# An mLSTM and two mixers in one kernel: gate rows prepared chunk by chunk

**Profiler page.** One profiled execution on the slowest core, in us unless ns is written; L12 is line 12 of the kernel. 1 busy time (PEld: TensorE's weight loads), 2 busy tenths in 40 slices (PEclk: granted clock), 3 DMA queues, 4 the chain that ended last, 5 costly groups with the idle time before them and its releaser, 6 DMA issues.

```text
span 367.0 us, 6131 instructions
## 1 busy us (share of the span) xinstructions
PE 358.5 (98%) x2339; PEld 347.4 (95%) x2339; DVE 194.4 (53%) x423; ACT 152.4 (42%) x323; POOL 129.2 (35%) x128
## 2 busy tenths in 40 slices
PE   8899999999999999999999999999999999999996
PEld 3788898999999999999999999999999999999996
DVE  7878764555343352144951686447934784431321
ACT  4678798889573232011341244505305302320310
POOL 6248878988988000010035300734414100000000
PEclk9999999999999999999999999999999999999999
DMA  7968999862434000003032100614051101001001
GB/s 155 249 178 227 239 297 280 208 192 55 147 99 138 20 0 0 20 28 121 1 109 71 56 0 8 226 54 162 2 161 38 36 2 54 0 20 36 1 18 38
DMA packets 18753, 34.36 MB, mean 94 GB/s; under 512 B 2637, under 2 KB 7893, under 8 KB 18725
## 3 DMA queue, kind: packets, MB, share of 16 engines
q1 hardware_dynamic: 17652, 32.40, 31.4%
q0 software_dynamic: 352, 1.31, 1.3%
q10 hardware_dynamic: 720, 0.27, 0.3%
HBM read 29.35 MB, written 4.62 MB: 93 GB/s over the span
## 4 chain that ended last, share of the span: by engine, by line
PE 90%; DVE 4%; ACT 3%; issue 2%; DMA 1%; ACTq 0%; DVEq 0%
PE ps L722 32%; PE ps L699 25%; PE ps L582 5%; PE ps L702 4%; PE ps L701 4%; PE ps L658 3%; PE ps L831 3%; PE ps L636 3%; PE ps L558 2%; PE ps L675 2%; PE ps L567 2%; PE ps L592 2%; PE ps L807 1%; PE ps L538 1%; PE ps L555 1%
## 5 line engine op out<-in xcount | busy, mean ns | idle before, releaser
L1015 ACT ACTIVATE h_hi<-ps 128x384 fp32r<-128x384 f32 x88 | 43.2, 491 | 117.9 <-PE ps L702 117.8
L1262 DVE SCALAR_TENSOR_TENSOR h_lo<-ps,h_hi 128x384 fp32r<-128x384 f32 x88 | 48.8, 555 | 54.5 <-ACT h_hi L1015 54.1
L1268 DVE TENSOR_TENSOR xt<-ps,xt 128x320 f32<-128x320 f32 x24 | 11.8, 490 | 65.6 <-PE ps L722 65.6
L722 PE MATMUL ps<-ch_hi,h_hi 128*128 128x320 f32 x144 | 45.1, 313 | 0.0
L722 PE MATMUL ps<-ch_hi,h_lo 128*128 128x320 f32 x144 | 44.5, 309 | 0.0
L722 PE MATMUL ps<-ch_lo,h_hi 128*128 128x320 f32 x144 | 44.5, 309 | 0.0
L722 PE MATMUL ps<-m_hi,h_hi 128*128 128x320 f32 x120 | 37.3, 311 | 0.0
L722 PE MATMUL ps<-m_hi,h_lo 128*128 128x320 f32 x120 | 37.1, 309 | 0.0
L722 PE MATMUL ps<-m_lo,h_hi 128*128 128x320 f32 x120 | 37.1, 309 | 0.0
L699 PE MATMUL ps<-uT_hi,ch_hi 128*128 128x384 f32 x96 | 32.5, 338 | 0.3 <-DVE xt L1444 0.3
L699 PE MATMUL ps<-uT_lo,ch_hi 128*128 128x384 f32 x96 | 32.1, 335 | 0.0
(11 more groups left out here) (165 smaller groups left out, 867.8 us busy)
## 6 DMA issues: line engine op xcount, KB each, us to landing
ch_raw<-in_ch SPq DMA_DIRECT2D x11, 384.0 KB, 6.2
vk<-in_vk SPq DMA_DIRECT2D x12, 328.0 KB, 4.9
raw<-in_kq SPq DMA_DIRECT2D x16, 240.0 KB, 3.6
m_raw<-in_m SPq DMA_DIRECT2D x11, 320.0 KB, 4.5
kq<-in_kq SPq DMA_DIRECT2D x16, 192.0 KB, 5.5
og<-in_o SPq DMA_DIRECT2D x12, 160.0 KB, 5.2
x_scratch<-xt SPq DMA_DIRECT2D x12, 160.0 KB, 2.2
out<-xt SPq DMA_DIRECT2D x12, 160.0 KB, 1.8
```

The costliest lines, as they stand in the source:

```text
L722: mm = pe.matmul(bank, h[hx][:, f, i * P:(i + 1) * P], w[wx][:, f], start=(f == 0 and hx == 0 and wx == 0), stop=(f == FCH[k] - 1 and hx = ...
L1015: act.activation(h[0][:, f], h_bank(k, f), ACT.Relu).then_inc(hhi_done, 1)
L1262: dve.scalar_tensor_tensor(out=h[1][:, f], in0=h_bank(k, f), scalar=0.0, in1=f32(h[0][:, f]), op0=ALU.max, op1=ALU.subtract).then_inc(hlo_ ...
L1268: dve.tensor_tensor(xt[:, tile], o_bank(n), xt[:, tile], ALU.add).then_inc(o_done, 1)
```

**Timings so far.**

| what | value |
|---|---|
| time, median of 3 runs (lowest to highest) | 369.07 us (368.69 to 369.14) |
| profiled execution: its own time, span | 368.92 us, 367.0 us |
| busy in the span: PE, DVE, ACT, POOL | 358.5, 194.4, 152.4, 129.2 us |
| granted TensorE clock, mean | 0.999 |
| PE busy in 10 to 15, 15 to 20, 20 to 25 us | 4.05, 4.45, 4.78 us |
| PE busy in 60 to 65, 70 to 80, 80 to 90 us | 4.19, 10.00, 10.00 us |
| DVE busy in 10 to 15, 15 to 20, 20 to 25 us | 4.76, 3.53, 4.72 us |
| ACT busy in 30 to 35, 35 to 40, 60 to 65 us | 4.83, 4.89, 4.95 us |
| POOL busy in 60 to 65, 90 to 100 us | 4.98, 9.92 us |
| chain that ended last, by engine | PE 90%, DVE 4%, ACT 3%, issue 2%, DMA 1% |

**Reference program.**

```python
def _attn_ref(q, k, v, i_gate, f_gate, o_gate):
    for t in range(S):
        m_new = np.maximum(f_gate[:, :, t] + m, i_gate[:, :, t])
        f_stab = np.exp(f_gate[:, :, t] + m - m_new)
        i_stab = np.exp(i_gate[:, :, t] - m_new)
        m = m_new
        C = f_stab * C + i_stab * np.einsum('bhd,bhe->bhde', vt, kt)
        n = f_stab * n + i_stab * kt
        h_tilde = np.einsum('bhde,bhe->bhd', C, qt)
        denom = np.maximum(np.abs(nq), 1.0)
        y[:, :, t] = sigmoid(o_gate[:, :, t]) * h_tilde / denom

def _moe_ref(x, w_tok1, w_tok2, w_ch1, w_ch2):     # d_tok 256, d_ch 1536
    h = np.maximum(xt @ w_tok1, 0.0) @ w_tok2
    u = x + h.transpose(0, 2, 1)
    return u + np.maximum(u @ w_ch1, 0.0) @ w_ch2

def _moe2_ref(x, w_ch1, w_ch2):
    u = x + np.real(np.fft.fft(np.fft.fft(x, axis=1), axis=2))
    un = (u - mean(u)) / np.sqrt(var(u) + 1e-06)
    return u + np.maximum(un @ w_ch1, 0.0) @ w_ch2
```

**Patch.**

- The first element's gate rows are made in five parts: chunks 0, 1, 2 and 3 one by one, then chunks 4 and 5 together. A part has eight steps instead of nine or ten: A and b are written into one tile `g_ab` (rows 0 and 64), ScalarE casts both into the high rows with one copy (two for the first part), and VectorE subtracts straight from it.
- The gates are loaded in three pieces (128, 128, 512 columns) between the first loads of keys and values; the small constants change queue and order, and GpSimd does other clears than before.
- ScalarE takes the exponential of an odd group of the first element (`weigh(n + 1)`) right behind that of the even one, with the operands of the next chunk (`spread`) next to it, ahead of tanh and casts.
- The second element's low rows are subtracted in thirds, behind groups 8, 9 and 10.
- Four warm-up matmuls instead of seven.

```diff
 NEG = -1.0e30
-WARM_UP = 7
+WARM_UP = 4
 Y_SPARE = 384
...
 FBASE = [sum(FCH[:k]) for k in range(2 * NBLK)]
-GATE_PARTS = [(0, 2 * CH), (2 * CH, 4 * CH), (4 * CH, S)]
-PART_OF = [0, 0, 1, 1, 2, 2]
+GATE_PARTS = [(c * CH, (c + 1) * CH) for c in range(4)] + [(4 * CH, S)]
+PART_OF = [0, 1, 2, 3, 4, 4]
+HI_ROWS = 64 + GR
 SP_PIECES = {2: (2,), 3: (3,), 4: (4, 5), 5: (6, 7, 8), 6: (9, 10), 7: (11, 12), 8: (13, 14)}
-GATE_AT = {1: (0,), 2: (1, 2), 3: (3, 4, 5), 4: (6,), 5: (7, 8)}
-SPLIT_AT = {2: (0,), 3: (1,), 4: (2,), 5: (3,), 6: (4,), 7: (5,), 8: (6,), 9: (7,), 11: (8,), 12: (9,), 13: (10,),
+GATE_AT = {1: range(8), 3: (14, 15), 5: (22, 23)}
+GATE_FIRST = {2: range(8, 14), 4: range(19, 22)}
+SPLIT_AT = {3: (0, 1), 5: (2, 3), 7: (4, 5), 9: (6, 7), 11: (8,), 12: (9,), 13: (10,),
             14: (11, 12, 13), 15: (14,), 16: (15,), 17: (16, 17), 18: (18,)}
...
     g_f, g_i = g_fi[:, 0], g_fi[:, 1]
-    g_m, g_A = [at(f"g_{n}", R_H + 26624 + 3072 * j, [GR, S]) for j, n in enumerate("mA")]
-    g_ah = at("g_ah", R_H + 20480 + 3072 * 4, [GR, S], F32R)
-    g_bh = at("g_bh", R_X1 + 6144, [GR, S], F32R)
+    g_m, g_x = [at(f"g_{n}", R_H + 26624 + 3072 * j, [GR, S]) for j, n in enumerate("mx")]
+    g_ab = at("g_ab", R_H + 20480 + 3072 * 4, [P, S])
     g_reset = at("g_reset", R_X1 + 3072, [GR, S])
...
         def _(sp):
-            sp.dma_start(g_fi[:, :, 0:2 * CH], a["fi"][:, :, 0:2 * CH]).then_inc(ld_gates, 16)
-            sp.dma_start(g_fi[:, :, 2 * CH:S], a["fi"][:, :, 2 * CH:S]).then_inc(ld_gates2, 16)
+            def load_gates(n):
+                cols = (slice(0, CH), slice(CH, 2 * CH), slice(2 * CH, S))[n]
+                sp.dma_start(g_fi[:, :, cols], a["fi"][:, :, cols]).then_inc(ld_gates[n], 16)
...
+            load_gates(0)
             load_qk(0)
+            load_gates(1)
             load_kv(0)
+            load_qk(1)
+            load_gates(2)
+            sp.dma_start(sel_raw[:, :, :].rearrange("p g m -> p (g m)"), a["sel"]).then_inc(ld_sel, 16)
             load_o(0)
-            load_qk(1)
             load_kv(1)
...
             load_o(1)
+            sp.dma_start(turned_rows[:, :], a["turned"]).then_inc(ld_rows, 16)
             load_piece(sp, 0)
...
         def _(act):
+            act.dma_start(roles[:, :], a["roles"]).then_inc(ld_roles, 16)
             act.dma_start(ident[:, :], a["ident"]).then_inc(ld_const, 16)
-            act.dma_start(roles[:, :], a["roles"]).then_inc(ld_const, 16)
             act.dma_start(mask_raw[:, :], a["mask"]).then_inc(ld_const, 16)
-            act.dma_start(turned_rows[:, :], a["turned"]).then_inc(ld_rows, 16)
-            act.dma_start(sel_raw[:, :, :].rearrange("p g m -> p (g m)"), a["sel"]).then_inc(ld_sel, 16)
-            act.wait_ge(ld_const, 48)
-            def pattern(t):
+            act.wait_ge(ld_roles, 16)
+            def pattern_r(t):
                 act.activation(R[:, t], roles[:, 0:4].unsqueeze(2).to_broadcast([P, 4, CH]),
-                               ACT.Copy).then_inc(rl_ready, 1)
+                               ACT.Copy).then_inc(rl_ready[t], 1)
+            def pattern_l(t):
                 act.activation(L[:, t], roles[:, 4:6].unsqueeze(2).to_broadcast([P, 2, CH]),
-                               ACT.Copy).then_inc(rl_ready, 1)
+                               ACT.Copy).then_inc(rl_ready[t], 1)
...
             def gates_hi(part):
                 cols = slice(*GATE_PARTS[part])
-                if part == 0:
-                    act.wait_ge(ab_zero, 2)
-                act.wait_ge(gate_step, gates_at(part, 4))
-                act.activation(AB[0][0:H, cols], g_A[0:H, cols], ACT.Copy).then_inc(ah_done, 1)
-            def sources_hi(part):
-                cols = slice(*GATE_PARTS[part])
-                act.wait_ge(gate_step, gates_at(part, 7))
-                act.activation(AB[0][64:64 + H, cols], f32(g_bh[0:H, cols]), ACT.Copy).then_inc(ab_hi, 1)
+                act.wait_ge(gate_step, gates_at(part, 5))
+                act.activation(AB[0][0:HI_ROWS, cols], g_ab[0:HI_ROWS, cols], ACT.Copy).then_inc(ab_hi, 1)
...
                 if cc < 2:
-                    act.wait_ge(rl_ready, 2 * cc + 2)
-                act.wait_ge(gate_step, gates_at(PART_OF[c], 8) if b == 0 else GATES)
-                act.wait_ge(ab_hi, PART_OF[c] + 1 if b == 0 else len(GATE_PARTS) + 2)
+                    act.wait_ge(rl_ready[cc], 2)
+                act.wait_ge(gate_step, gates_at(PART_OF[c], 7) if b == 0 else GATES + 2 * min(c // 2 + 1, 3))
                 if cc >= 2:
...
-            def attend(n):
-                cc, g = n // 2, n % 2
+            def weigh(n):
                 act.wait_ge(logw_done, n + 1)
...
                                    ACT.Copy).then_inc(mask_done, 1)
+            def attend(n):
+                cc, g = n // 2, n % 2
+                if g == 0 or n > NG // 2:
+                    weigh(n)
                 if g == 0 and 1 <= cc < NC:
                     decay(cc)
+                    if 2 < n < 10:
+                        spread(cc + 1)
+                    weigh(n + 1)
+                    if n == 2:
+                        gates_hi(2)
+                    if n in (2, 10):
+                        spread(cc + 1)
                 if n == 0:
+                    pattern_r(1)
+                    weigh(1)
+                    gates_hi(1)
+                if n == 1:
+                    spread(1)
                     select()
-                if n == 0:
                     gate(0)
-                if n == 1:
-                    gates_hi(1)
-                if n == 2:
-                    sources_hi(1)
                 if n == 5:
-                    gates_hi(2)
-                if n == 6:
-                    sources_hi(2)
+                    gates_hi(4)
                 if n == 7:
-                    act.activation(g_ah[32:32 + H, :], g_A[32:32 + H, :], ACT.Copy).then_inc(ah_done, 1)
-                    act.activation(AB[1][0:H, :], g_A[32:32 + H, :], ACT.Copy).then_inc(ab_hi, 1)
-                    act.activation(AB[1][64:64 + H, :], f32(g_bh[32:32 + H, :]), ACT.Copy).then_inc(ab_hi, 1)
+                    act.activation(AB[1][0:HI_ROWS, :], g_ab[0:HI_ROWS, :], ACT.Copy).then_inc(ab_hi, 1)
                 if n == 9:
-                    act.activation(g_ea[32:32 + H, :], g_A[32:32 + H, :], ACT.Exp).then_inc(ea_ready, 1)
-                if g == 0 and cc >= 1:
+                    act.activation(g_ea[32:32 + H, :], g_ab[32:32 + H, :], ACT.Exp).then_inc(ea_ready, 1)
+                if g == 1 and 1 <= cc < NC or g == 0 and cc >= NC:
                     gate(cc)
-                    if cc + 1 < NCC:
-                        spread(cc + 1)
-                if g == 0 and 2 <= cc <= NC:
+                if g == 0 and NC <= cc < NCC - 1:
+                    spread(cc + 1)
+                if g == 1 and 2 <= cc < NC or g == 0 and cc == NC:
                     result_hi(cc - 2)
...
                         split_hi(m)
+                if n == 3:
+                    gates_hi(3)
...
-            pattern(0)
-            gates_hi(0)
+            pattern_r(0)
+            pattern_l(0)
+            act.wait_ge(ld_const, 32)
             act.activation(identr[:, :], ident[:, :], ACT.Copy).then_inc(const_ready, 1)
             act.activation(mask[:, :], mask_raw[:, :], ACT.Copy).then_inc(const_ready, 1)
-            sources_hi(0)
+            pattern_l(1)
+            first = slice(*GATE_PARTS[0])
+            act.wait_ge(gate_step, gates_at(0, 4))
+            act.activation(AB[0][0:64, first], g_ab[0:64, first], ACT.Copy).then_inc(ab_hi, 1)
+            act.wait_ge(gate_step, gates_at(0, 5))
+            act.activation(AB[0][64:HI_ROWS, first], g_ab[64:HI_ROWS, first], ACT.Copy).then_inc(ab_hi, 1)
             spread(0)
-            pattern(1)
-            spread(1)
             for n in range(NG // 2):
...
             dve.memset(W[0][:, :, :].rearrange("p a b -> p (a b)"), 1.0).then_inc(warm_ready, 1)
-            dve.memset(kq[:, 0].rearrange("p r a t -> p (r a t)"), 0.0).then_inc(clear[0], 1)
+            dve.memset(kq[:, 1].rearrange("p r a t -> p (r a t)"), 0.0).then_inc(clear[1], 1)
             dve.memset(eps[:, :], 1e-6)
-            dve.wait_ge(ld_gates, 16)
...
                 if step == 0:
+                    if part < 3:
+                        dve.wait_ge(ld_gates[part], 16)
                     dve.tensor_tensor_scan(g_m[:, cols], g_f[:, cols], g_i[:, cols],
...
                                            ALU.add, ALU.max).then_inc(gate_step, 1)
+                elif step == 1:
+                    ready(0)
+                    dve.tensor_tensor(g_x[:, lag], g_f[:, lag], g_m[:, prev], ALU.add).then_inc(gate_step, 1)
+                elif step == 2:
+                    dve.tensor_tensor(g_i[:, cols], g_i[:, cols], g_m[:, cols], ALU.subtract).then_inc(gate_step, 1)
+                elif step == 3:
+                    ready(1)
```

(110 more changed lines are left out.)

**Effect.** New time over old: 1.044, so slower.

The changed kernel takes 386.0 us (median of 6 runs, 381.9 to 387.9), the kernel before 368.6 us: 1.044 times as long (95% interval 1.039 to 1.049). The ratios in this document are estimated from the single fast executions of both kernels, here without one slow execution of 387.9 us, and so are not exactly the quotients of the medians. The profiled execution took 383.84 us, with a span of 382.0 us.

The account below looks back on a forecast made before the run. TensorE works almost without a gap after about 14 us, so its earlier start and vanished waits count: -1.9 start, -1.0 waits, +0.7 new wait and VectorE instructions, +0.3 ScalarE and GpSimd, about -1.9 us: 367.1 us, between 365.4 and 369.0.

Parts of the forecast that it names:

- The start: Serial chain before TensorE's mask matmul, on 128 columns: 3.4 us instead of 5.3, matmul from 9.29 to about 7.4; -1.9 us.
- the eight warm-up passes: TensorE before its first real matmul: eight passes end near 6.6 us, where fourteen filled it to 9.31 us.
- The waits: TensorE up to 66 us, waiting 1.0 + 0.8 + 0.7 + 0.7 us for exponentials and weight products: perhaps 1 us removed.
- the term put at +0.7 us: Chunk 1's operands after the first product, a new wait ahead of the third log-weights, more VectorE instructions: 0.7 us added.
- ScalarE's order: Odd exponentials ahead of tanh and casts, with only four short gate steps before the first product: perhaps 1 us of waits removed.
- The way to slower: Gate steps in blocks of eight between products and the later output-gate load delay exponentials, waits double: 370.5 us; slower 0.10.

**Why the prediction was wrong.**

The prediction was 367.1 us, 1.9 us less than before; the kernel takes 386.0 us, 17.4 us more.

**Main cause.** The change put VectorE's gate steps, and the subtractions of the second element, directly ahead of work that TensorE waits for. TensorE then stands still, its clock falls to half, and the matmuls behind are slow as well. In the changed kernel this happens in two stretches.

- From 19 to 36 us the kernel goes from 1.5 us ahead of the one before to 6.7 us behind. Two casts of ScalarE wait for the gate steps (ScalarE idle for 1.91 and 7.21 us), the copies of the mask behind them come late, and TensorE stands still for 1.50 and 2.67 us. GpSimd was idle until 26.98 us and had no part in the first of these waits. With the two casts alone moved behind the exponentials the kernel still took 384.2 us, because VectorE's products (its multiplications by the weights, `S`) were late next: one gate subtraction ahead of a product was held for 3.30 us beside GpSimd.
- From 57 to 71 us it goes from 8.2 to 14.2 us behind. Two subtractions of the second element's rows, ahead of the product of group 11, took 1.76 and 2.34 us beside GpSimd's work instead of 0.41 us, and TensorE stood still for 3.07 us. With only these rows put back to the form before, the kernel took 378.7 us, 7.3 us less. With GpSimd's subtractions of eleven weight pieces replaced by zero writes, and VectorE's program untouched, the six subtractions took 0.41 to 0.58 us each and the kernel 377.5 us, 8.5 us less. In the profiled executions both shorten the way from group 12 to group 15 from 18.5 to about 13 us. They overlap and are not to be added.

With the two casts moved, the second element's rows put back and GpSimd's subtractions of weight pieces spread out one by one as before, the whole computation took 373.7 us: 12.3 of the 17.4 us came back.

**The start: right in size, with two errors that nearly cancel.** The chain from the gates to the first matmul was said to shrink from 5.3 to 3.4 us and so to bring that matmul from 9.29 to about 7.4 us. It came at 7.53 us. The scan took 0.42 us (forecast 0.4), the subtractions 0.28 us (forecast 0.25), and from the first scan to the finished operands it was 3.41 us. But the smaller load of gates also let the first scan start 0.60 us earlier (3.42 against 4.02 us), which was not forecast, and the eight warm-up passes, said to end near 6.6 us, lasted in the profiled execution to 8.09 us, so that the matmul stood behind them although its operands were ready at 6.83 us. In the run with the two casts moved the same passes ended at 7.0 us, and the matmul came right behind them. The shorter warm-up was needed: with seven matmuls again the kernel took 388.6 us, 2.6 us more.

**The waits: wrong, and the step that failed.** The prediction took 1.0 us off TensorE's waits, because exponentials move ahead of tanh and casts, and put 0.7 us on for a new wait and for more instructions on VectorE. The waits for exponentials, 1.0 us in the kernel before, did vanish, and the new wait ahead of the third log-weights came (1.05 us). But TensorE's time without work grew by 9.1 us in all: the term put at +0.7 us is the one that failed. The sum counted the added instructions by their length and did not ask behind which product each one lands. In the kernel before, VectorE had one short cast between the state's sum and the product of group 5, and needed 2.7 us for that stretch; with three gate steps there it needed 4.6 us in a run where GpSimd wrote zeros and the two casts were moved, and TensorE waited 2.37 us. In the kernel that took 373.7 us, where these three steps were not held at all, it needed 4.0 us, and TensorE waited 1.79 us.

**ScalarE's order: half right.** The exponentials of odd groups did move up, but two casts that wait for late gate steps now stood ahead of the exponentials of groups 4 and 6: ScalarE was idle for 7.2 us in front of one, and TensorE waited 2.7 us for the mask copy behind it. It was a real wait but not the limit: with the two casts behind the exponentials the mask copies' waits fell from 4.6 to 0.5 us, and the kernel still took 384.2 us, whose interval overlaps that of the changed kernel. Once the second element's rows were put back, moving the casts was worth 3.2 us (378.7 to 375.5 us).

**The clock: missing.** The prediction took the matmuls' length as given. In the changed kernel the granted clock is at 0.50 (1.2 GHz) from 24.5 to 31.3 us and from 62.0 to 68.8 us, the first time after TensorE had stood still for 1.5 and 0.4 us, the second time within a wait of 3.1 us. TensorE's busy time grew by 5.9 us, with 1.2 us less of warm-up: about 7 of the 15 us of span are slower matmuls, the other 8 are idle time beyond the shorter warm-up. The two levels are those that the Trainium skill gives in "TensorE: Matmul & The Clock Gate", Part 1: The HAM clock gate, 1.2 and 2.4 GHz; the rows agree, with 0.50 and 1.00. The clock is an amplifier and not the cause: an execution of the 373.7 us kernel whose profile shows a clock of 1.0 throughout still took 372.9 us.

**The hold by GpSimd: missing.** The longest hold was seen with the two casts moved: a VectorE subtraction of 8x256 with both inputs in SBUF, 0.41 us elsewhere, took 6.53 us, from inside one GpSimd instruction to 0.28 us after the sixth, where GpSimd's run ended. In the changed kernel two such subtractions took 1.76 and 2.34 us and ended while GpSimd's run went on: VectorE got its turn at a border between two GpSimd instructions, but not at the first border, and GpSimd's next instruction took 0.17 us longer than its like. At which border the turn comes no run here shows. An instruction with one input in PSUM took its usual 0.49 us beside such a run. The Trainium skill says in "SBUF — State Buffer", section "SBUF: two separate sides", that a VectorE instruction with two SBUF inputs and a GpSimd instruction that reads SBUF need the same port pair under an exclusive lock: whichever starts first has it for its whole instruction, and the other blocks. The traces agree that the one blocks the other; the hold lasted longer than one instruction of GpSimd, up to six, and there the measurement decides.

**The way to slower: named, with the wrong size.** The prediction's other side was that gate steps in blocks between products hold the exponentials back, ending at 370.5 us, with a chance of 0.10. The direction and the place were right, but what came late were the mask copies (4.6 us of waits) and the products (4.5 us), and 370.5 us lacked the hold and the clock.

**What stays open.** The kernel with the two casts moved, the second element's rows as before and GpSimd's subtractions one by one took 373.7 us, 5.0 us above the kernel before, and no variant had a lower median. What is seen in it are waits of 5.5 us for products and 1.3 us for the keys of chunk 2. These keys were used at 19.3 us with such a wait, and at 20.3 us without one in the kernel before, while the DMA engines were fully busy (a share of 1.05 from 18 to 22 us, 0.67 before), so the loads alone take back about a microsecond of the earlier start; from variant to variant this wait was 0 to 2.4 us. How the rest divides between the number of gate steps and GpSimd's hold was not separated: with three of the steps moved ahead of the spread of operands that they stood behind, the hold struck the next step (1.88 us), and the time was 374.8 us. That GpSimd's reading and not its length does the holding is likely from one timeline, where a subtraction ended inside a zero write, and not tested by a run of its own.

**What to carry to other kernels.**

Before small vector instructions are moved between others, list for each the product or copy that stands behind it on the same engine and who waits for that; the sum of their lengths says nothing. Look in the timeline at what GpSimd does at that moment: beside it an instruction of VectorE with both inputs in SBUF lasted up to 6.53 us instead of 0.41 us, one with an input in PSUM kept its 0.49 us. A TensorE that is always busy has no slack for a wait of 2 to 3 us: it may pay once for the wait and once more at half clock, so price both (here about 8 us of idle time and 7 us of slower matmuls).

**What the runs showed of the hardware.**

- One VectorE subtraction of 0.41 us was held for 6.53 us across six GpSimd instructions that follow each other, one of 0.42 us for 3.58 us across four, others for 1.76 and 2.34 us across two. It got its turn at a border between two instructions or at the end of GpSimd's run, but not at every border. Beside shorter work of GpSimd, half of it zero writes, the same gate subtraction took 1.25 us.
- Length on VectorE: 8x256 in 0.41 us, 8x128 in 0.28 us, and 8x768 in 1.11 us. Cutting in three costs little by itself (0.12 us); it offers more chances to be held.
- After TensorE had been idle for 1.5 and 0.4 us between 21.4 and 23.8 us, the granted clock fell from 1.00 to 0.50 for 6.8 us. In the 373.7 us kernel, waits of 1.30, 1.12, 2.53 and 1.79 us between 18 and 35 us left the profiled execution at 1.00. The same code took 372.9 to 376.1 us from run to run, and the changed kernel 381.9 to 387.9 us, where the kernel before took 368.4 to 370.4 us in 27 executions.
